# Twelve attention units ahead of the first block, over three PSUM banks, without filler products

## What was changed

Twelve units run ahead of the first block instead of ten. They rotate over three banks (`ps_t`, `ps_g`, `acc[0]`), a unit's outputs follow its transposes by three units instead of two, and no filler products stand between them. In the first block, scores and outputs stand one step further behind the transposes. The powers of the decay are scanned from one instead of from a power that squarings and a reciprocal gave, and the factors of the first pair of heads are made first. ScalarE instead of VectorE scales the carried state, into two slots. The r and k of the first chunk are loaded by ScalarE's queue; the order of the other loads, and GpSimd's order of work, are changed. The first slice of weights is rounded in three parts.

```diff
-WARM_UP = 10
-FILLERS = 2
+WARM_UP = 6
-LEAD = 10
+LEAD = 12
...
+        def begun(at, later):
+            return begins.get(at - later - 1) if at - later - 1 < 3 * NF - 3 else begins.get(at - later)
         def scores_at(at):
-            return begins.get(at - 1)
+            return begun(at, 1)
         def outputs_at(at):
-            return begins.get(at - 2)
+            return begun(at, 2)
...
         def unit_bank(a):
-            return ps_g if a < LEAD and a % 2 else ps_t
+            return (ps_t, ps_g, acc[0])[a % 3] if a < LEAD else ps_t
         def increment_of(a):
-            if a < LEAD:
-                return (ps_v, acc[0])[a % 2][:, 0:2 * D]
-            return ps_y[:, DM:DM + 2 * D]
+            if a >= LEAD:
+                return ps_y[:, DM:DM + 2 * D]
+            if a % 2:
+                return ps_v[:, 0:2 * D]
+            return acc[2 if a < PAIRS else 1][:, DM:DM + 2 * D]
...  SyncE: the order of the loads
             load_chunk(1)
             load_weights(0)
+            load_chunk(2)
+            sp.dma_start(g_all[:, :], rms_g.partition_broadcast(P)).then_inc(gain_in, 16)
             load_weights(1)
-            load_chunk(2)
             load_weights(2)
             load_chunk(3)
+            load_chunk(4)
             load_weights(3)
             load_weights(4)
-            load_chunk(4)
...  GpSimd
             scale_first()
+            scale(1)
             start_bonus(0)
-            scale(1)
             finish_bonus(0)
             start_bonus(1)
-            split_weights(0)
             scale(2)
             norm_factor(0)
             finish_bonus(1)
-            split_weights(2)
+            split_weights(0)
             norm_factor(1)
+            scale(3)
             start_bonus(2)
             finish_bonus(2)
-            scale(3)
             norm_factor(2)
-            split_weights(4)
+            split_weights(2)
...  ScalarE
+            def carry_state(a):
+                pair = a % PAIRS
+                act.wait_ge(state_done, updates_before(a - 1))
+                act.activation(carried[:, a % 2, :], state[:, pair, :], ACT.Copy,
+                               scale=w_end[:, pair:pair + 1]).then_inc(carry_done, 1)
...  VectorE
-            chain(dve.tensor_tensor(w_tmp[:, 0, :], w_col[:, :], w_col[:, :], ALU.mult))
-            for _ in range(5):
-                chain(dve.tensor_tensor(w_tmp[:, 0, :], w_tmp[:, 0, :], w_tmp[:, 0, :], ALU.mult))
-            chain(dve.reciprocal(w_tmp[:, 1, :], w_tmp[:, 0, :]))
             for a in range(PAIRS):
-                last = dve.tensor_tensor_scan(powT[:, a, :], ..., w_tmp[:, 1, a:a + 1], ALU.mult, ALU.add)
+                dve.tensor_tensor_scan(powT[:, a, :], ..., one[:, 0:1], ALU.mult, ALU.add).then_inc(powT_done, 1)
...
-            for q in range(LEAD + 2):
-                if 1 <= q <= LEAD:
-                    mask_scores(q - 1)
-                a = q - 2
...
+            for q in range(1, LEAD + 3):
+                a = q - 3
+                if a >= 0 and a % PAIRS == 3 and a < LEAD - 1:
+                    add_bonus(a // PAIRS)
+                if a >= 0:
+                    update_state(a)
+                if q in (8, 12):
+                    normalise(q // 4 - 2)
+                if q <= LEAD:
+                    mask_scores(q - 1)
+                if q in (4, 8):
+                    head_sums(q // 4 - 1)
+                if q == 10:
+                    input_lo(0)
...  TensorE
             pe.wait_ge(powT_done, 1)
+            for m, place in enumerate((ps_x, ps_y)):
+                pe.transpose(place[:, 0:P], powT[:, 0, m:m + P], ident).then_inc(fac_turned, 1)
...
-            for q in range(LEAD + 2):
-                if q < LEAD:
-                    turn(q)
-                if 2 <= q <= LEAD:
-                    scores(q - 1)
-                warm_up(FILLERS if q >= 2 else 0, (ps_y if q <= 8 else acc[1])[:, 0:2 * P], ident, cst[:, :])
-                if q >= 2:
-                    outputs(q - 2)
-                    if q == 8:
-                        turn_input(0)
-            warm_up(FILLERS, acc[1][:, 0:2 * P], ident, cst[:, :])
-            turn_input(1)
-            warm_up(FILLERS, acc[1][:, 0:2 * P], ident, cst[:, :])
+            warm_up(1, acc[0][:, 0:P], ident, ident)
+            turn(0)
+            warm_up(3, acc[0][:, 0:P], ident, ident)
+            turn(1)
+            scores(0)
+            scores(1)
+            turn(2)
+            for q in range(3, LEAD + 3):
+                outputs(q - 3)
+                if q == 12:
+                    turn_input(1)
+                if q < LEAD:
+                    turn(q)
+                if q <= LEAD:
+                    scores(q - 1)
+                if q == 9:
+                    turn_input(0)
```

More of the change, by code:

```diff
@@ L114, in fused_attention_ffn @@
         state = sb("state", [P, PAIRS, 2 * D])
-        carried = sb("carried", [P, 2 * D])
+        carried = sb("carried", [P, 2, 2 * D])
         w_col = sb("w_col", [P, PAIRS])
         w_end = sb("w_end", [P, PAIRS])
-        w_tmp = sb("w_tmp", [P, 3, PAIRS])
+        one = sb("one", [P, 1])
         zero = sb("zero", [P, 1])
@@ L159, in fused_attention_ffn @@
         wide_in = sem("wide_in")
+        first_in = [sem("first_r_in"), sem("first_k_in")]
+        gain_in = sem("gain_in")
         chunk_in = [sem(f"chunk_in{n}") for n in range(RING)]
@@ L162, in fused_attention_ffn @@
         pads_done = sem("pads_done")
-        powers = sem("powers")
+        w_clamped = sem("w_clamped")
+        w_end_done = sem("w_end_done")
         powT_done = sem("powT_done")
@@ L168, in fused_attention_ffn @@
         r0_done = sem("r0_done")
+        whi_first = sem("whi_first")
         gate_done = sem("gate_done")
@@ L270, in chunk_ended_at, with ended_before @@
         def chunk_ended_at(at):
-            return chunk_after(outputs_at(at))
+            return chunk_after(LEAD - 1) if at == 0 else chunk_after(outputs_at(at))
+        def ended_before(at, later):
+            return chunk_ended_at(at - later - 1) if at - later - 1 < 2 * NF - 6 else \
+                chunk_ended_at(at - later) if at - later >= 2 * NF - 6 else None
         def input_at(at):
-            return chunk_ended_at(at - 3)
+            return ended_before(at, 3)
         def chunk_begun_at(at):
@@ L391, in load_chunk @@
                     sp.wait_ge(y_done, c - RING + 1)
-                for tile, src in zip(raw_of(c), (r, k, v)):
+                for tile, src in list(zip(raw_of(c), (r, k, v)))[0 if c else 2:]:
                     t0 = P * (c % CS)
@@ L462, in _ @@
             sp.dma_start(u_all[:, :], u.rearrange("h d -> (h d)").partition_broadcast(P)).then_inc(wide_in, 16)
-            sp.dma_start(g_all[:, :], rms_g.partition_broadcast(P)).then_inc(wide_in, 16)
             load_chunk(1)
             load_weights(0)
+            load_chunk(2)
+            sp.dma_start(g_all[:, :], rms_g.partition_broadcast(P)).then_inc(gain_in, 16)
             load_weights(1)
-            load_chunk(2)
             load_weights(2)
             load_chunk(3)
+            load_chunk(4)
             load_weights(3)
             load_weights(4)
-            load_chunk(4)
-            for m in range(5, 8):
-                load_weights(m)
             load_chunk(5)
-            for m in range(8, NF):
+            for m in range(5, NF):
                 load_weights(m)
@@ L564, in scale_first @@
                 _, kk, _ = raw_of(0)
-                pool.wait_ge(*loaded(0))
+                pool.wait_ge(first_in[1], 16)
                 for n, hh in enumerate(FIRST_HEADS):
@@ L586, in start_bonus @@
                 if c == 0:
-                    pool.wait_ge(wide_in, 32)
+                    pool.wait_ge(first_in[0], 16)
+                    pool.wait_ge(wide_in, 16)
                 pool.tensor_tensor(bonus[:, c % 2, :], rr, kk, ALU.mult).then_inc(bonus_step, 1)
@@ L603, in split_weights @@
             def split_weights(m):
-                pool.wait_ge(whi_done, m + 1)
+                if m:
+                    pool.wait_ge(whi_done, m)
+                else:
+                    pool.wait_ge(whi_first, 3)
                 pool.tensor_tensor(w_lo[:, m % NF, :], stage_of(m), w_hi[:, m % NF, :].bitcast(f32),
@@ L613, in part_sums @@
                     pool.wait_ge(*wlo_of(10))
-                    pool.wait_ge(whi_done, NF)
+                    pool.wait_ge(whi_done, NF - 1)
                 if i >= 2:
@@ L819, in input_hi_attention, with split_first @@
                          ps_x[:, 0:DM].rearrange("p (m t) -> p m t", m=KC)).then_inc(xhi_done, 1)
+            def split_first(n):
+                cols = slice(n * DM, (n + 1) * DM)
+                act.wait_ge(*weights_loaded(0))
+                act.copy(w_hi[:, 0, cols], stage_of(0)[:, cols]).then_inc(whi_first, 1)
             def split_weights(m):
@@ L902, in beside @@
                     read_turned(a)
+                    if carries(a):
```

(122 more changed lines are left out.)

17 lines of the change are left out of this document (5 added, 12 removed).

## The program it belongs to

```
for t in range(S):
    cur = einsum('bhd,bhe->bhde', u * k[t], v[t])
    y[t] = einsum('bhd,bhde->bhe', r[t], state + cur)
    state = w * state + einsum('bhd,bhe->bhde', k[t], v[t])
x = y / sqrt(mean(y * y) + 1e-6) * rms_g
x = (silu(x @ w_gate) * (x @ w_val)) @ w_out
out = (sigmoid(x @ w2_gate) * (x @ w2_val)) @ w2_out
```

## The kernel as it stood

| what | before |
|---|---|
| three runs, median (lowest to highest) | 1051.8 us (1048.72 to 1052.36) |
| the profiled execution, its span | 1052.07 us, 1050.3 us |
| TensorE products, VectorE, ScalarE, GpSimd busy | 98%, 61%, 45%, 46% |
| squarings and reciprocal of the decays on VectorE | from 3.46 to 4.82 us |
| first transposes of unit 0 | at 10.48 us |
| first gate product of the first block | at 40.86 us |
| first gate product of the second block | at 107.12 us |

### One profiled run, no edit

How to read it: one execution, slowest core, us unless ns; L and a number is a source line. 1 busy time by engine, 2 the same in 40 slices (tenths; PEclk the granted TensorE clock), 3 DMA queues, 4 the chain that set the end, 5 groups by cost and what they waited for, 6 DMA issues and landing times. The chain is left out here.

```text
span 1050.3 us, 17792 instructions
## 1 busy us (share of the span) xinstructions
PE 1028.9 (98%) x6018; PEld 963.5 (92%) x6018; DVE 642.2 (61%) x1266; ACT 473.0 (45%) x1148; POOL 480.8 (46%) x583
## 2 busy tenths in 40 slices
PE   8989999999999999999999998999999999999997
PEld 8888999999888888888888887999999999999997
DVE  4678455665455454555444546768766866686674
ACT  3444333433433343333333425557555755575551
POOL 5446264676466356545221921725362634262221
PEclk9999999999999999999999999999999999999998
DMA  6444122324223132222123268655665575556521
GB/s 155 114 114 114 31 76 76 109 78 124 84 82 106 38 106 89 86 62 90 53 69 121 90 228 289 206 164 158 212 199 156 154 252 152 162 157 195 165 75 48
DMA packets 129888, 132.29 MB, mean 126 GB/s; under 512 B 80129, under 2 KB 100098, under 8 KB 129282
## 3 DMA queue, kind: packets, MB, share of 16 engines
q1 hardware_dynamic: 129794, 131.10, 41.9%
HBM read 101.19 MB, written 29.88 MB: 125 GB/s over the span
## 5 line engine op out<-in xcount | busy, mean ns | idle before, releaser
L687 POOL TENSOR_TENSOR xh<-stage,xh 128x384 fp32r<-128x384 f32 x93 | 95.9, 1053 | 209.6 <-ACT xh L895 208.2
L1463 PE MATMUL acc<-xh,arena 128*128 128x512 f32 (+2 forms) x756 | 169.2, 368 | 0.6 <-DVE xh L1125 0.5
L1422 PE MATMUL ps_g<-xh,arena 128*128 128x512 f32 (+2 forms) x756 | 168.8, 367 | 0.1
L1422 PE MATMUL ps_v<-xh,arena 128*128 128x512 f32 (+2 forms) x756 | 168.7, 367 | 0.0
L1463 PEld LDWEIGHTS acc<-xh,arena 128*128 128x128 f32 x756 | 128.7, 189 | 16.6 <-DVE xh L1125 1.4
L1422 PEld LDWEIGHTS ps_g<-xh,arena 128*128 128x128 f32 x756 | 129.0, 189 | 15.6 <-DVE xh L1104 0.3
L1422 PEld LDWEIGHTS ps_v<-xh,arena 128*128 128x128 f32 x756 | 128.9, 189 | 15.2
L804 ACT COPY dec<-ps_t 64x128 f32<-64x128 f32 x182 | 47.3, 260 | 166.2 <-PE ps_t L1375 165.0
L835 ACT CAST xh<-hid 128x512 fp32r<-128x512 f32 (+2 forms) x84 | 47.0, 559 | 131.5 <-DVE hid L1120 130.5
L1510 PE MATMUL acc<-arena,xh 128*128 128x384 f32 x288 | 96.9, 336 | 2.1 <-DVE xh L1179 2.1
L1511 PE MATMUL acc<-arena,xh 128*128 128x384 f32 x288 | 96.9, 337 | 0.0
(11 more groups left out here) (217 smaller groups left out, 2443.3 us busy)
## 6 DMA issues: line engine op xcount, KB each, us to landing
arena<-w_parts SPq DMA_DIRECT2D x160, 384.0 KB, 3.5
w_parts<-xh SPq DMA_DIRECT2D x24, 512.0 KB, 2.7
raw<-in_r SPq DMA_DIRECT2D x24, 192.0 KB, 2.8
raw<-in_k SPq DMA_DIRECT2D x24, 192.0 KB, 3.5
raw<-in_v SPq DMA_DIRECT2D x24, 192.0 KB, 3.6
w_down<-xh SPq DMA_DIRECT2D x12, 384.0 KB, 2.6
dec<-y SPq DMA_DIRECT2D x4, 1152.0 KB, 7.4
arena<-w_down SPq DMA_DIRECT2D x4, 1152.0 KB, 6.7
```

Source lines behind the costliest of these rows:

```text
L687: pool.tensor_tensor(h_part(p, u, 1), sig[:, u, :], h_part(p, u, 0).bitcast(f32), ALU.subtract).then_inc(hlo2_done, 1)
L1422: last = pe.matmul(out_ap, lhs, rhs, start=(done == 0), stop=(done == total - 1))
L1463: last = pe.matmul(acc[m][:, 0:tokens(n)], x, z, start=(f == 0 and e == 0), stop=(f == NF - 1 and e == 2))
```

## Timing with the edit

Run time went down by 0.65%.

The changed kernel took 1045.06 us (median of six runs, 1042.42 to 1046.09) against 1050.86 us for the kernel before beside it. The medians differ by 5.8 us. The ratio on record is 0.9935, with a 95% interval of 0.9922 to 0.9949, which makes the kernel faster by about 6.8 us (5.4 to 8.2). The forecast was 1039.5 us, within 1033 to 1047 us. The profiled execution is the shortest of the six (1042.42 us, span 1040.5 us), so its trace shows more gain than the median does: 9.8 us in the span.

The account below looks back on a forecast made before the run. It took filler, not TensorE's needed work, to fill the first 41 us, with TensorE bounding later blocks. Lead -8 us, two units less -2.6 and waits about -2 made about -12.5 us: 1039.5 us, range 1033 to 1047.

Parts of the forecast that it names:

- without filler TensorE needs some 1.2 to 1.4 us a unit, and three banks hide the latency: Lead: filler takes 1.03 of 2.17 us a unit; without it 1.2 to 1.4 us, latency hidden by three banks, three units' distance.
- The start of the lead: First transpose at about 8 us, some 2.5 us before 10.48: squarings (1.36 us) go, pair 0 stops waiting for other pairs.
- the first gate product at 33 us: End of the lead: first gate product near 33 us instead of 40.86 us, though two more units stand before it.
- twelve units at 1.7 to 2.2 us: Lead: the twelve units ahead of the first block take 20 to 26 us; GpSimd and VectorE allow 1.6 to 1.7 each.
- 2 us for the last input: End of the lead: the last input adds 2 us after the twelve units, before the first gate product.
- its other case: Lower clock through the lead: units 2.6 us or more, gate product 41 us or later, 1053 us; within 0.5% had chance 0.11.
- the forecast's 8 us: Lead: the gain from the first gate product beginning near 33 us instead of 40.86 us, about -8 us.
- the 4.6 us of the forecast: First block: -2.6 us for two units less, and about 2 us less waiting for transposed operands and masked scores.
- two units less: First block: it carries eight units for ten, at some 1.3 us each, -2.6 us.
- 2 us of waits less: First block: the extra step between transposes, scores and outputs takes about 2 us off TensorE's 7.4 us of waits.
- the 3.7 us that the forecast counted: First block: TensorE's wait for transposed operands, counted within the 7.4 us together with masked scores.
- All later blocks are bound by TensorE, so the gain stays: After the first block: the gain of about 12.5 us is kept to the end; scaled states on ScalarE cost nothing.

## Looking back

### Why the prediction was right in its direction and half short in its size

The forecast was faster by 12 us, to 1039.5 us; the kernel got faster by 6.8 us, to 1045.06 us.

**The main cause of the gain** is the time of the filler products, and it is only to be had with the new order around them. With two fillers put back into every unit of the changed kernel, and nothing else, it took 1052.29 us, 1.0014 of the kernel before: the whole gain gone. With the fillers taken out of the kernel before, and nothing else, it took 1052.62 us, 1.0013 of it: no gain either. There the two banks and the distance of two units show the latency instead, in waits of up to 1.85 us for masked scores and a clock of 0.66 and 0.79 in two stretches of the lead. In the changed kernel a unit takes 1.30 us instead of 2.17 us. The step "without filler TensorE needs some 1.2 to 1.4 us a unit, and three banks hide the latency" was right for units without a product on a carried state; with one they take 1.53 us. Which part of the new order is needed was not separated: the banks and the distance, twelve units for ten, or GpSimd's order. With ten units ahead in the new order the kernel took 1049.84 us, but there TensorE stood still for 11.3 us behind two late splits of weights.

**The start of the lead** was forecast at 8 us and came at 8.31 us, from 10.48 us. That is 2.17 of the 3.47 us by which the first gate product came earlier. Where both orders happened to start at the full clock (the changed kernel with fillers in every unit, the kernel before without any) it came at 7.89 and 9.40 us. No run put the old start back alone, so what it is worth in the end is not shown.

**The step that failed is the first gate product at 33 us.** The forecast got it from twelve units at 1.7 to 2.2 us and 2 us for the last input, all at the full clock; the low clock stood only in its other case, as one that lasts through the whole lead and takes all of the gain. The product came at 37.39 us, so that the forecast's 8 us became 3.5. It is 4.4 us later than forecast, and some 3 us of that is low clock over parts of the lead:

- At the start the products took as long as at the lower level until 15.1 us. The run with four fillers at the end of the lead has the same program up to there; its products were at the full length from 9.75 us on, and its tenth unit's last product began at 28.07 us instead of 29.32. That is 1.25 us.
- At the end the clock fell behind TensorE's wait of 1.92 us for the normalisation, to 0.62 between 30 and 40 us. With four fillers in that wait the stretch from the second input's transposes to the first gate product took 3.98 us instead of 5.73, so 1.75 us are the clock's there.

With GpSimd's splits cut into parts, and no filler, the products were at the full length in both places, and the first gate product came at 33.76 us. That is near the forecast, though the same two waits were there (1.52 and 1.01 us). So the pace was right, and the 2 us for the last input were not far off: in the changed kernel it costs TensorE waits of 1.92 and 0.81 us, with the products of the last two units between them. These waits come from a serial chain, here from all engines' timeline of the changed kernel:

```profile
26.72 0.56 DVE L1127 TENSOR_TENSOR y_eps<-acc,bonus 128x384 f32<-128x384 f32 x1 [0.71 <-PE ps_v L1443]
28.05 0.51 ACT L832 ACTIVATE junk<-y_eps 128x385 bf16<-128x385 f32 x1
28.72 0.56 POOL L615 TENSOR_TENSOR stat<-stat 128x1 f32<-128x1 f32 x1
29.78 0.55 DVE L1109 SCALAR_TENSOR_TENSOR state<-ps_v,w_end,carried 64x48 f32<-64x48 f32 x2 [0.22 <-PE ps_v L1443]
30.36 1.25 DVE L1133 SCALAR_TENSOR_TENSOR y_eps<-y_eps,stat,g_all 128x384 f32<-128x384 f32 x1
32.24 0.48 ACT L841 CAST xh<-ps_x 128x384 fp32r<-128x384 f32 x1 [1.51 <-PE ps_x L1452]
36.20 0.55 DVE L1109 SCALAR_TENSOR_TENSOR state<-ps_v,w_end,carried 64x48 f32<-64x48 f32 x2 [1.16 <-PE ps_v L1443]
36.78 0.56 DVE L1140 TENSOR_TENSOR xh<-ps_x,xh 128x384 fp32r<-128x384 f32 x1
```

Bonus, mean square, factor, normalisation, transposes, high part, low part: from 26.72 us to the end of the last at 37.34 us, these are 10.6 us. Twice VectorE's fixed order holds the chain: the normalisation stands behind the tenth unit's state update (29.78 us), for 1.1 us, and the low part behind the update of the last unit (36.20 us), for 4.1 us, of which TensorE feels only the last 0.81. No run changed the place of these two operations, so what a better order would give stays open.

**What the clock is worth in the whole kernel** is less. With few fillers in the wait the kernel took 1044.52 us (0.9934 of the kernel before), with many, which kept the clock at 1.00 through the whole first block, 1043.75 us (0.9931), and without any 1045.06 us (0.9935): not told apart. By the traces the fillers bring the second block 0.7 to 1.1 us nearer. With few, the low clock only moved behind the next wait. In the two profiled executions whose products were at the full length from 9.5 us on, the second block began 9.6 us (few fillers) and 10.1 us (splits in parts) earlier than in the kernel before, against 7.23 us in the changed kernel's. How many of the six runs of each kernel began like this is not on record, so how much of the missing 5 us in the time is the clock stays open.

**The first block** got 3.76 us shorter (66.26 to 62.50 us), close to the 4.6 us of the forecast (two units less, 2 us of waits less), but in part by luck, since the waits did not go as forecast. In the changed kernel with many fillers, where the clock was full, the block takes 61.36 us, and its waits sum to 8.0 us, as in the kernel before: those for transposed operands are gone (2.7 us; the 3.7 us that the forecast counted hold 1.0 us of the lead), those for masked scores rose from 3.7 to 5.5 us, and one of 1.20 us for a split is new. What got shorter is TensorE's own work, by 4.8 us; the products of two units are some 3.5 us of it, where the forecast had 2.6. With 3.4 to 8.6 us of low clock in it, in the four other kernels with twelve units, the block took 62.5 to 63.7 us. In the changed kernel 8.6 us at half the clock made it only 1.1 us longer, so TensorE's pace is not all that sets its length. The 1.89 us wait for masked scores begins with this pair, and they stand in the changed kernel's timeline like this:

```profile
54.04 2.65 POOL L622 TENSOR_TENSOR arena<-stage,arena 128x1152 fp32r<-128x1152 f32 x1 [1.30 <-ACT arena L851]
54.30 2.67 DVE L1161 TENSOR_TENSOR xh<-hid,xh 128x256 fp32r<-128x256 f32 x1 [1.56 <-ACT xh L863]
...
56.90 0.41 DVE L1096 TENSOR_TENSOR scoreT<-ps_t,cst 128x256 f32<-128x256 f32 x1
...
57.36 0.46 PE L1434 MATMUL ps_y<-state,rT 128*128 128x96 f32 x2 [1.89 <-DVE scoreT L1096]
```

A subtraction that takes 0.43 us alone stands still on VectorE until GpSimd's split of weights is done, and the mask waits behind it in order. With the split cut into six parts the longest such subtraction fell from 2.69 to 1.23 us and this wait was gone, but the splits grew from 2.64 to as much as 5.02 us, TensorE waited 3.58 us for one of them, the block stayed at 63.24 us and the time was 1043.49 us. That would fit a block that needs the work of the two engines together; it is not shown, as no run takes work off one of them.

**"All later blocks are bound by TensorE, so the gain stays"** was right. The stretch from the second block to an early product of the second layer took 545.7 us in the changed kernel and in all five runs made from it, and 546.6 us in both kernels of the old order. So the 7.23 us of lead at the second block are 8.08 us there, and scaling the states on ScalarE cost nothing. What differs after that is where the clock falls. From the same product to the end the profiled runs took 394.9 us in the changed kernel and 396.6 us in the kernel before, whose clock was 0.83 from 1030 to 1040 us; with the splits in parts it was 399.2 us, with a clock of 0.83 from 640 to 650 us and from 1020 to 1030 us. The six runs of the changed kernel had mean granted clocks of 0.986 to 0.994, those of the kernel before 0.994 to 0.999. The two with 0.986 took 1045.20 and 1046.09 us, those with 0.993 and 0.994 1042.42 and 1044.22 us. So the fillers had paid for a steadier clock too, and the median may gain less than the trace for that; no run separates it.

### What to carry to other kernels

Filler products on the critical engine can be taken out with profit only when the order around them hides the latency that they covered; try both halves, since either alone can be worth nothing, as here (1.0014 and 1.0013 of the kernel before). Price a low clock in parts: a stretch at the start and one behind each long wait, with the rows of a run where it was full beside them, and not only as all or nothing. Where a pipelined lead ends in a serial chain over several engines, forecast the chain's end from its own rows, with the place that each of its operations has in its engine's queue. Where several engines share in setting a stage's length, clock or waiting time given back to one of them can move to the next wait.

### What the runs showed of the hardware

VectorE's operations with two operands in SBUF are held by GpSimd's: 0.43 us alone, 2.67 us when started 0.26 us after a GpSimd subtraction of 2.65 us, and the normalisation 1.25 us beside GpSimd's scaling against 0.62 us without. The mask, which has one operand in PSUM, took 0.42 us beside GpSimd's splits too. The hold goes both ways: a part of a split that takes 0.59 us alone took 1.70 us when it started 0.49 us after a VectorE subtraction of 1.74 us. The Trainium skill, page "SBUF — State Buffer", section "SBUF: two separate sides", says that the port pair that the two engines share is an exclusive lock for a whole instruction, taken by whichever starts first; these rows agree.

The clock's falls depend on more than the length of the wait in front of them. With fillers in every unit, the clock stayed at 1.00 from 50 to 60 us behind a wait of 1.90 us at 50.13 us, and fell to 0.83 from 60 to 70 us behind one of 1.88 us at 65.08 us. The start differs between executions too. The Trainium skill, page "TensorE: Matmul & The Clock Gate", section "What's actually happening", says that the number of slow products at a kernel's start varies between runs of the same kernel. These traces agree: under the same program the second unit's transposes took 0.42 us at 10.01 us in the changed kernel and 0.27 us at 9.75 us in the run with four fillers behind the tenth unit.
